# GpSimd's adding transfer is issued at the head of the next slot instead of behind its own slot's work

## The edit

The block that issues the adding transfer moves from behind the square to the head of the slot, and its lag goes from 2 to 3. The transfer for chunk pair `j-2`, issued late in slot `j` before, is issued first in slot `j+1` now. SyncE's copy, the negatives and TensorE's product keep their lags.

```diff
 LAG_NEG = 2
+LAG_ACC = 3
...
             def slot(at, at2, tile, first, j):
                 p = j % PAIRS
                 next_tile = first // PAIRS + 1 < TILES
+                if is_split(first, LAG_ACC):
+                    gb = (j - LAG_ACC) % G_BUFS
+                    neg, low, c0 = split_of(first, j, LAG_ACC)
+                    pool.wait_ge(*neg_made(tile, j, LAG_ACC))
+                    pool.sem_inc(lo_begun, 1)
+                    pool.wait_ge(g_copied[gb], ring_count(tile, j, LAG_ACC))
+                    pool.sem_inc(lo_next, 1)
+                    nc.gpsimd.dma_start(low.bitcast(F32), neg.bitcast(F32),
+                                        accum_op=ALU.add).then_inc(glo_ready[gb], 16)
                 if runs(first, LAG_SQ):
...
-                if is_split(first, LAG_NEG):
-                    gb = (j - LAG_NEG) % G_BUFS
-                    neg, low, c0 = split_of(first, j, LAG_NEG)
-                    pool.wait_ge(*neg_made(tile, j, LAG_NEG))
-                    pool.sem_inc(lo_begun, 1)
-                    pool.wait_ge(g_copied[gb], ring_count(tile, j, LAG_NEG))
-                    pool.sem_inc(lo_next, 1)
-                    nc.gpsimd.dma_start(low.bitcast(F32), neg.bitcast(F32),
-                                        accum_op=ALU.add).then_inc(glo_ready[gb], 16)
                 if p == Q_SUM_SLOT and next_tile:
                     q_divide(tile(0, 2))
```

## What the kernel has to compute

```python
scale = 1.0 / np.sqrt(q.shape[-1])
def sm(a, b):                                  # softmax over the last axis
    s = scale * (a @ b.transpose(0, 2, 1)); s = s - s.max(-1, keepdims=True)
    e = np.exp(s);  return e / (e.sum(-1, keepdims=True) + 1e-09)
x = sm(q, agents) @ (sm(agents, k) @ v)        # attention through the agents
h = x @ w_in1                                  # layer 1
g = (a0 + a1*h + a2*h**2 + a3*h**3) / (1.0 + |b0|*|h| + |b1|*h**2 + 1e-06)
x = g @ w_out1
r = np.maximum(x @ w_in2, 0.0)                 # layer 2
out = (s * (r * r) + b) @ w_out2
```

## The kernel as it stood

| | before |
|---|---|
| median of 3 runs | 1194.66 us |
| profiled execution | 1193.8 us, span 1191.8 us |
| granted TensorE clock, mean | 0.996 |
| TensorE matmul busy | 1175.8 us (99%) |
| VectorE busy | 1072.0 us (90%) |
| ScalarE busy | 1079.1 us (91%) |
| GpSimd busy | 635.2 us (53%) |
| square, L961 | 208 x 1783 ns |
| adding transfers issued, L983 | 141 single, 45 of a pair |

### Its profile

One profiled execution on the slowest core, in us unless ns is written; L12 is line 12 of the kernel. 1 busy time (PEld: TensorE's weight loads), 2 busy tenths in 40 slices (PEclk: granted clock), 3 DMA queues, 4 the chain that ended last, 5 costly groups with the idle time before them and its releaser, 6 DMA issues.

```text
span 1191.8 us, 16208 instructions
## 1 busy us (share of the span) xinstructions
PE 1175.8 (99%) x4658; PEld 812.0 (68%) x4658; DVE 1072.0 (90%) x1126; ACT 1079.1 (91%) x1323; POOL 635.2 (53%) x490
## 2 busy tenths in 40 slices
PE   8999999999999999999999999999999999999998
PEld 3776666667667676666766767667676767667665
DVE  3799989999999999999999999999999999999940
ACT  4599989999999999999999999999999999999963
POOL 0121456556646656555665565565566565556565
PEclk9989999999999999999999999999999999999999
DMA  9830024545445444445445445454454554454440
GB/s 372 312 96 9 1 67 100 125 116 133 116 120 128 124 116 123 115 124 129 122 113 132 121 118 131 109 130 116 124 132 107 133 124 115 124 127 123 115 100 17
DMA packets 63043, 144.70 MB, mean 121 GB/s; under 512 B 7144, under 2 KB 47656, under 8 KB 61096
## 3 DMA queue, kind: packets, MB, share of 16 engines
q0 software_dynamic: 27072, 57.27, 27.3%
q1 hardware_dynamic: 35944, 87.09, 19.0%
HBM read 23.42 MB, written 6.39 MB: 25 GB/s over the span
## 4 chain that ended last, share of the span: by engine, by line
PE 77%; DVE 10%; issue 6%; ACT 4%; DMA 3%; DVEq 0%; ACTq 0%; SPq 0%; POOLq 0%
PE acc L616 23%; PE acc L546 8%; PE hid L588 6%; PE hid L590 6%; PE hid L589 6%; PE hid L522 6%; PE hid L523 6%; DVE work L917 3%; DVE work L885 3%; PE acc L559 3%; PE acc L555 3%; PE acc L554 3%; DVE work L899 3%; ACT work L699 1%; PE acc L441 1%
## 5 line engine op out<-in xcount | busy, mean ns | idle before, releaser
L961 POOL TENSOR_TENSOR work<-work 128x960 f32<-128x960 f32 x208 | 370.9, 1783 | 248.5 <-DVE work L917 108.2
L616 PE MATMUL acc<-work,wout_sb 128*128 128x480 f32 x832 | 368.3, 565 | 0.0
L885 DVE TENSOR_TENSOR work<-work,hid 128x960 f32<-128x960 f32 x208 | 238.7, 1148 | 32.6 <-ACT work L699 32.4
L899 DVE SCALAR_TENSOR_TENSOR work<-work,coef_den 128x960 f32<-128x960 f32 x208 | 260.2, 1251 | 0.0
L890 DVE SCALAR_TENSOR_TENSOR work<-work,coef,hid 128x960 f32<-128x960 f32 x208 | 252.5, 1214 | 6.5
L917 DVE SCALAR_TENSOR_TENSOR work<-work,coef 128x960 f32<-128x960 f32 x208 | 251.9, 1211 | 5.9 <-ACT work L732 4.2
L729 ACT ACTIVATE work<-hid 128x960 f32<-128x960 f32 x208 | 204.0, 981 | 33.0 <-PE hid L590 32.2
L616 PEld LDWEIGHTS acc<-work,wout_sb 128*128 128x128 f32 x832 | 157.1, 189 | 102.4 <-issue 89.0
L522 PE MATMUL hid<-q_att,aw_hi 113*128 113x480 f32 x416 | 224.0, 539 | 1.8 <-DVE work L890 1.7
L699 ACT ACTIVATE work<-hid,coef 128x960 f32<-128x960 f32 x208 | 225.3, 1083 | 0.0
L724 ACT ACTIVATE work<-work 128x960 f32<-128x960 f32 x208 | 211.2, 1015 | 2.2 <-DVE work L899 2.2
(11 more groups left out here) (126 smaller groups left out, 1291.0 us busy)
## 6 DMA issues: line engine op xcount, KB each, us to landing
g_lo<-work SPq DMA_DIRECT2D x141, 240.0 KB, 2.7
g_lo<-g_neg POOLq DMA_DIRECT2D x141, 240.0 KB, 3.2
pair_lo<-work SPq DMA_DIRECT2D x45, 480.0 KB, 2.8
pair_lo<-pair_neg POOLq DMA_DIRECT2D x45, 480.0 KB, 4.4
outT<-w_in_sb SPq DMA_DIRECT2D x26, 240.0 KB, 3.4
work<-v SPq DMA_DIRECT2D x6, 1024.0 KB, 8.3
work<-qT SPq DMA_DIRECT2D x12, 480.0 KB, 4.2
work<-kT SPq DMA_DIRECT2D x5, 1024.0 KB, 7.2
```

The lines of the kernel that those rows point to most:

```text
L616: mm = nc.tensor.matmul(acc2[:, 0:TILE], wout2_sb[:, 2 * po + c, :], rbuf[:, (j - LAG_OUT2) % R_BUFS, c, :], start=(po == 0 and c == 0), s ...
L885: nc.vector.tensor_tensor(u, u, h, ALU.mult).then_inc(v_ready, 1)
L899: nc.vector.scalar_tensor_tensor(out=q, in0=y, scalar=B_RATIO, in1=y, op0=ALU.add, op1=ALU.mult).then_inc(den1_ready, 1)
L961: nc.gpsimd.tensor_tensor(r, r, r, ALU.mult).then_inc(sq_ready, 1)
```

## Timing with the edit

New time over old: 1.0281, so slower.

The kernel after takes 1228.9 us (1227.53 to 1229.98) against 1194.92 us in the same comparison: 1.0281 times the time, 95% interval 1.0263 to 1.0298, 34 us more. The forecast was 1214 us, between 1200 and 1226: slower was right, the size was too small and the range did not hold the time.

The account below looks back on a forecast made before the run. TensorE, its matmuls busy for 99% of the span, was taken as the bound, so its waits add to the end. Position 3 gave 22.5 x 1.0 = 22 us, position 4 little or nothing; likeliest 1214 us, between 1200 and 1226.

Parts of the forecast that it names:

- position 3: GpSimd slot where the transfer falls behind division and x_lo: begins near 617.35, lands 620.65, TensorE waits about 1.0 us.
- position 4: GpSimd slot where the transfer falls behind the q_split subtraction: begins 622.46, lands 625.76, pays little or nothing more.
- the forecast's own 3.3 us: Time from the adding transfer's beginning on GpSimd to its landing, taken as 3.3 us.
- the first wait: TensorE's wait for position 3's low part, about 1.0 us; it moves position 4's product from 625.12 to about 626.1.
- a discount: Waits made up in part and a division starting later or earlier: sum 22 us, likeliest time put at 1214 us.
- Its way to the other side: VectorE's reciprocal and the landing leave slack, transfers arrive before TensorE's products: stays at 1195 us; within 0.2% 0.09.
- The rival explanation: Rival A of the experiments: VectorE's lost time costs by itself; square alone late, 20 to 34 us more; no chance given.

## Afterwards

### Why the forecast had the direction right and the size wrong

The main cause of the 34 us: in two of a tile's eight slots (positions 3 and 4) the adding transfer now stands behind work that it used to stand before, it lands after TensorE wants the low part, and TensorE, whose matmuls were busy for 99% of the span, waits. In the tile compared it loses 1.58 us; over the 22 tiles its products come 31.6 us later in all, 25.7 us at position 3 and 5.9 us at position 4. The weight load of the product of line 559 (560 in the kernel after) waited 1.2 us for it in the whole kernel before and 40.9 us in the kernel after, pauses of 0.2 us included. With only the transfer of position 3 late the kernel took 25.7 us more, with only that of position 4 late 17.6 us more.

**The forecast said: in six slots of eight nothing changes, in two the transfer falls behind other work.** Right. In GpSimd's list only what lies between the old and the new place matters here; that was the division, x_lo and the subtraction, and the waits are at exactly the two products that read those transfers.

**It said: TensorE is the bound, so its waits add to the end.** Right: in the kernel after and in four kernels with parts of the change, the time for which the weight load of this product waited for the adding transfer, less the usual pauses, and the added time agree within 3 us.

**For position 3 it said: the division and x_lo start 0.6 us sooner, so the transfer is 2.3 us late and the wait 1.0 us.** The mechanism was right, the size was not: the transfer was 2.82 us late and the wait 1.28 us in the tile compared. The forecast's own figures give less than it wrote: a landing at 620.65 and a product at 619.89 are 0.76 us apart, and nothing was said of the rest. The 0.53 us by which the transfer came later than forecast is what lies between 0.76 and 1.28. The division did start 0.45 us sooner, but it took 1.40 us instead of 0.94 and ended where it had ended, relative to TensorE. It started 0.17 us after VectorE's product of line 918, whose two tensors lie in SBUF as the division's do, and that ended at 720.24. Nothing is gained by starting sooner behind an instruction that one has to sit out. The Trainium skill, "SBUF — State Buffer", sections "Who interferes with whom" and "Summary: rules for kernel authors", says that a VectorE instruction with two SBUF inputs and a GpSimd instruction that reads SBUF exclude each other and the second to issue blocks until the first has finished. The trace agrees: the division's row ends 0.36 to 0.38 us after the end of that product in 22 of 25 divisions before and in 23 of 25 after, although the divisions began at different times in that product; the shortest row is 0.51 us. No run isolates the division.

**For position 4 it said: little or nothing more.** Wrong, and the step that failed is the start of the subtraction, which the sum took from the trace before. The conversion that it waits for came 0.91 us later. The transfer's issue had moved in front of the square, the square began 0.59 us and ended 0.90 us later, and VectorE's `scalar_tensor_tensor` of line 899, which reads both its inputs from SBUF, ran into it and took 2.50 instead of 1.60 us. With the square alone pushed back by 0.49 us that instruction took 0.49 us longer. By the same rule of the Trainium skill VectorE here waits for the square's end: the stretched instruction less its usual 1.21 us would have begun at 724.39, 0.19 us before the square's recorded end at 724.58, and in the kernel before at 619.48, 0.20 us before the square's end at 619.68. In 43 of the 44 stretched instructions of the kernel after this difference is 0.17 to 0.20 us. Had the subtraction kept its start, the transfer would have landed, by the forecast's own 3.3 us, at 625.76, before the product, which the first wait alone moves to 626.40 (625.12 and 1.28); that is an estimate. In fact the transfer began at 623.32 instead of 622.46 and the product at 626.70 (both less the 104.00 us between the tiles). So position 4 added 0.30 us per tile on top, where the forecast had nothing.

**It took the second product as cheap because the first wait shields it.** True as far as it goes: alone, position 4 cost 17.6 us, and with position 3 it added 8 us (34.0 less 25.7). But it means that position 4 holds a wait of its own nearly as large. With x_lo moved behind the transfer, the first wait fell to 0.14 us, the second rose to 1.28 us, and the kernel still took 29.0 us more than the one before. With the transfer of position 3 in its old place, the late square and the late transfer of position 4 took 31.1 us more.

**It took off a discount.** The sum gave 22 us and the forecast took 19, for waits that might be made up and for a division that might start at another time. Hardly anything was made up: with position 3 alone late, some 2 us in three tiles; elsewhere the product after a wait followed at its usual distance or later. So three things make the forecast short: position 3 was 25.7 us and not 22, position 4 was 5.9 us and not nothing, and the discount took off 3; some 2.8 us of the whole are not placed. The upper bound of 1226 had no room for an effect that made the second transfer later. With the transfer of position 3 alone late the kernel took 1221.9 us, within the range.

**Its way to the other side,** that the landing leaves enough slack, did not come. The transfer of position 3 landed about 1.5 us before its product in the kernel before (615.06 and 3.3 against 619.89, an estimate), and it was made 2.82 us later.

**The rival explanation** that VectorE's lost time costs by itself does not hold. VectorE was busy 30 us longer in the kernel after, but the waits are for the transfer, and with the square alone made late VectorE was busy 9.8 us longer and the kernel took 4.1 us more. With position 3 alone late it was 15.4 us longer and the kernel took 25.7 us more. What it does in the main is to make a transfer late. Where the 4.1 us of the late square go (TensorE waits longer for q_att) was read from the trace and not tested.

### What to carry to other kernels

When an instruction moves in an in-order queue, list what lies between its old and its new place, and for each such piece compare the slack of what waits for it; then look at what the moved instruction itself now pushes back, here a square by 0.59 us. Two waits close behind each other can hide one another, so a cost that looks like 0.3 us in the trace can be 1.3 us as soon as the first is cured, and single edits do not add up to the whole. A start taken from the trace before is only good if everything that it waits for keeps its time, on the other engines too.

### What the runs showed of the hardware

- VectorE's `scalar_tensor_tensor` with both inputs in SBUF and GpSimd's square shut each other out: 1.21 us alone, up to 2.50 us when the square was already running, and moving the square by 0.49 us lengthened it by 0.49 us. The time that it waits is shown as part of one long row, not as idle time.
- The other way round, the division on GpSimd took 0.94 us when it started 0.62 us into VectorE's product and 1.40 us when it started 0.17 us into it; both ended 0.37 us after that product. Its shortest row is 0.51 us.
- Issuing the adding transfer lets the next row on GpSimd begin 0.60 us later (721.88 to 722.48), but that row is then 0.3 us longer (the square: 2.10 us, 1.78 in most slots), so the work behind it ends 0.9 us later: 2.64 us from the end of x_lo to the end of the square with the transfer between them, 1.74 without.
